# Another order of the buffers in SBUF: w_out, x, queries and keys first, then the gate, value and expert weights and the ring of gated steps

### What is the reference?

```python
# q, k, v: 4 x 8 x 576 x 64 f32
q_s = softmax(q, over the 64); k_s = softmax(k, over the 576)
attn = q_s @ (k_s^T @ v)                          # per batch and head
x = attn as 2304 x 512
x = (sigmoid(x @ w_gate) * (x @ w_val)) @ w_out   # 512 -> 1536 -> 512
e = argmax(x @ route, axis=1); p = softmax(x @ route)[e]   # 8 experts
out = p * (relu(x @ w1[e]) @ w2[e])               # 512 -> 1024 -> 512, at most 576 tokens an expert
```

### What does the change do?

Four areas (w_out with the experts' hidden rows and results; x with the low half of the expert rows; the turned queries with the gathered rows; keys, queries and values with the high half of the expert rows) are declared ahead of the area of the gate, value and expert weights instead of behind it. Everything declared after them, the ring of gated steps first, follows the same total size as before. Which buffers share an area, the instructions, the waits and the transfers are the same.

```diff
         WP, WP2 = FC // 2, 2 * P
+        with ExitStack() as raw_out:
+            wo_raw = sb("wo_raw", [P, FC, D], F32, raw_out)
+        with ExitStack() as moe1_out:
+            wo_lo = sb("wo_lo", [P, FC, D], F32R, moe1_out)
+            wo_hi = sb("wo_hi", [P, FC, D], F32R, moe1_out)
+        hid = sb("hid", [P, FC2, 2 * SLOTS], F32R)
+        y_row = sb("y_row", [P, YC, D])
+        pad = sb("pad_t4", [P, 2 * FC * D - 2 * FC2 * SLOTS - YC * D])
...
+        with ExitStack() as tiles_x:
+            x_hi = sb("x_hi", [P, KC, T], F32R, tiles_x)
+            x_lo = sb("x_lo", [P, KC, T], F32R, tiles_x)
+        xd_lo = sb("xd_lo", [P, KC, SLOTS], F32R)
+        pad = sb("pad_x", [P, 2 * KC * T - KC * SLOTS])
+
+        with ExitStack() as turned:
+            q_T = sb("q_T", [P, KC, 2 * T], F32, turned)
+        xr_buf = sb("xr_buf", [G, GB, D])
+
+        with ExitStack() as kqv:
+            k_buf = sb("k_buf", [G, 2, J, DH], F32, kqv)
+            q_buf = sb("q_buf", [G, 2, J, 2, DH], F32, kqv)
+            v_buf = sb("v_buf", [G, 2, J, DH + 1], F32, kqv)
+        xd_hi = sb("xd_hi", [P, KC, SLOTS], F32R)
+        pad = sb("pad_kqv", [P, 3 * 2 * J * DH + 2 * J * (DH + 1) - KC * SLOTS])
+
         with ExitStack() as raw:
             wg_raw = sb("wg_raw", [P, WP, KC, WP2], F32, raw)
             pad = sb("pad_r0", [P, WP, KC, WP2], F32, raw)
             wv_raw = sb("wv_raw", [P, WP, KC, WP2], F32, raw)
-            pad = sb("pad_r1", [P, WP, KC, WP2], F32, raw)
-            wo_raw = sb("wo_raw", [P, FC, D], F32, raw)
         with ExitStack() as moe1:
             wg_lo = sb("wg_lo", [P, WP, KC, WP2], F32R, moe1)
             wg_hi = sb("wg_hi", [P, WP, KC, WP2], F32R, moe1)
             wv_lo = sb("wv_lo", [P, WP, KC, WP2], F32R, moe1)
             wv_hi = sb("wv_hi", [P, WP, KC, WP2], F32R, moe1)
-            wo_lo = sb("wo_lo", [P, FC, D], F32R, moe1)
-            wo_hi = sb("wo_hi", [P, FC, D], F32R, moe1)
...
-        hid = sb("hid", [P, FC2, 2 * SLOTS], F32R)
-        y_row = sb("y_row", [P, YC, D])
...
-            x_hi = sb("x_hi", [P, KC, T], F32R, tiles_x)
...
-            k_buf = sb("k_buf", [G, 2, J, DH], F32, kqv)
...
         with ExitStack() as first_v:
```

### What does the profiler show before the change?

One profiled execution on the slowest core, in us unless ns is written; L12 is line 12 of the kernel. 1 busy time (PEld: TensorE's weight loads), 2 busy tenths in 40 slices (PEclk: granted clock), 3 DMA queues, 4 the chain that ended last, 5 costly groups with the idle time before them and its releaser, 6 DMA issues.

```text
span 768.7 us, 11439 instructions
## 1 busy us (share of the span) xinstructions
PE 727.6 (95%) x4292; PEld 656.8 (85%) x4292; DVE 382.1 (50%) x849; ACT 292.8 (38%) x507; POOL 270.2 (35%) x240
## 2 busy tenths in 40 slices
PE   1889999999989999999999999999997999999996
PEld 1689999999889988898899989998986998998984
DVE  8745433543377645676444437723862342442532
ACT  2656643113344433543521132432543333433432
POOL 4567641221343332343322232153463442241202
PEclk9999999999999999999999999999999999999998
DMA  9982299900112111121010002222105543351331
GB/s 206 277 277 52 50 121 138 242 6 1 42 40 54 47 35 53 47 47 32 5 38 1 1 1 96 99 52 78 42 1 142 201 107 107 130 169 62 110 123 48
DMA packets 87989, 64.94 MB, mean 84 GB/s; under 512 B 47364, under 2 KB 77576, under 8 KB 87816
## 3 DMA queue, kind: packets, MB, share of 16 engines
q1 hardware_dynamic: 83592, 54.85, 30.2%
q0 software_dynamic: 4352, 9.49, 4.0%
HBM read 49.32 MB, written 15.00 MB: 84 GB/s over the span
## 4 chain that ended last, share of the span: by engine, by line
PE 87%; DVE 5%; DMA 2%; issue 2%; ACT 2%; POOL 1%; SPq 0%; POOLq 0%; DVEq 0%; ACTq 0%
PE val_ps L1083 9%; PE val_ps L1085 9%; PE val_ps L1084 9%; PE gate_ps L1083 8%; PE gate_ps L1085 8%; PE gate_ps L1084 8%; PE acc_ps L1154 7%; PE acc_ps L1156 6%; PE acc_ps L1155 6%; PE acc_ps L1252 3%; PE acc_ps L1251 3%; PE acc_ps L1253 3%; PE attn_ps L1112 1%; DVE k_part L832 1%; PE misc_ps L1130 1%
## 5 line engine op out<-in xcount | busy, mean ns | idle before, releaser
L553 POOL TENSOR_TENSOR h_lo<-h_act,h_hi 128x384 fp32r<-128x384 f32 x72 | 84.7, 1177 | 272.9 <-ACT h_hi L713 272.9
L964 DVE TENSOR_TENSOR h_act<-val_ps,h_act 128x384 f32<-128x384 f32 x72 | 40.0, 556 | 183.6 <-PE val_ps L1085 183.5
L713 ACT ACTIVATE h_hi<-h_act 128x384 fp32r<-128x384 f32 x72 | 37.8, 525 | 241.8 <-DVE h_act L964 241.8
L897 DVE SCALAR_TENSOR_TENSOR product_buf<-row_buf,wr_all 128x512 bf16<-128x512 f32 x144 | 120.8, 882 | 0.6 <-ACT row_buf L685 0.5
L1083 PE MATMUL val_ps<-x_hi,wv_hi 128*128 128x384 f32 x288 | 99.4, 345 | 0.0
L1083 PE MATMUL gate_ps<-x_hi,wg_hi 128*128 128x384 f32 x288 | 98.3, 341 | 0.0
L1085 PE MATMUL val_ps<-x_hi,wv_lo 128*128 128x384 f32 x288 | 97.3, 338 | 0.0
L1084 PE MATMUL val_ps<-x_lo,wv_hi 128*128 128x384 f32 x288 | 96.9, 337 | 0.0
L1085 PE MATMUL gate_ps<-x_hi,wg_lo 128*128 128x384 f32 x288 | 96.8, 336 | 0.0
L1084 PE MATMUL gate_ps<-x_lo,wg_hi 128*128 128x384 f32 x288 | 96.6, 335 | 0.0
L1154 PE MATMUL acc_ps<-wo_hi,h_hi 128*128 128x512 f32 x216 | 89.3, 414 | 0.0
(11 more groups left out here) (187 smaller groups left out, 1493.8 us busy)
## 6 DMA issues: line engine op xcount, KB each, us to landing
w_raw<-in_moe_w SPq DMA_DIRECT2D x36, 512.0 KB, 6.5
k_buf<-in_k SPq DMA_DIRECT2D x16, 288.0 KB, 3.2
q_buf<-in_q SPq DMA_DIRECT2D x32, 144.0 KB, 3.8
v_buf<-in_v SPq DMA_DIRECT2D x32, 144.0 KB, 3.9
moe_rows<-row_buf SPq DMA_DIRECT2D x18, 256.0 KB, 2.2
out_rows<-zeros SPq DMA_DIRECT2D x1, 4608.0 KB, 23.5
wg_raw<-in_moe_w_gate SPq DMA_DIRECT2D x6, 512.0 KB, 8.0
wv_raw<-in_moe_w_val SPq DMA_DIRECT2D x6, 512.0 KB, 7.2
```

Of the source, the lines that this page charges most:

```text
L553: pool.tensor_tensor(h_lo[:, s, :], h_act[:, s, :], h_hi[:, s, :].bitcast(F32), ALU.subtract).then_inc(h_lo_set, 1)
L713: act.activation(h_hi[:, s, :], h_act[:, s, :], ACT.Copy).then_inc(h_hi_set, 1)
L897: dve.scalar_tensor_tensor(out=product_buf[:, x % 2, :], in0=row_buf[:, g, :], scalar=1.0, in1=wr_all[:, e, :], op0=ALU.mult, op1=ALU.mult ...
L964: dve.tensor_tensor(h_act[:, s, :], val_ps[:, 0:T], h_act[:, s, :], ALU.mult).then_inc(gated, 1)
```

### How long did it take before?

| | |
|---|---|
| time, median of 3 runs | 773.35 us (772.22 to 774.32) |
| profiled execution | 770.29 us, span 768.7 us |
| TensorE matmul, weight load | busy 727.6 us (95%), 656.8 us (85%) |
| VectorE, ScalarE, GpSimd | busy 382.1 us (50%), 292.8 us (38%), 270.2 us (35%) |
| chain that ended last | TensorE 87%, VectorE 5%, DMA 2%, ScalarE 2%, issue 2%, GpSimd 1% |
| DMA | 64.94 MB, 84 GB/s over the span |

### What did the forecast say?

TensorE, busy 95% of the span, was taken to bound the kernel. With no instruction, byte or wait added or removed, the terms summed to zero: 773.5 us, with 80% between 767 and 781 us.

### What happened to the run time?

New time over old: 1.004, so close to no change.

The changed kernel takes 774.75 us (median of 22 runs, 772.02 to 776.75) against 771.52 us of the kernel before, timed beside it: ratio 1.004, interval 1.0031 to 1.0049. It is slower by 3.2 us, just more than the 0.3% that the forecast called no change. The profiled execution took 773.72 us.

A forecast was written before the change was run, and what follows sets the result against it.

The forecast's parts named there:

- no change: Whole kernel: time within 0.3% of the kernel before, forecast at 773.5 us; chance 0.48.
- The sum is zero unless an access costs something else at another address: Whole kernel: instructions, bytes, waits and sharing stay, only distances from the front of a partition change; so zero.
- the exception: Any engine's access to a moved buffer: it might cost something else at another address; no pair compared showed this.
- the places showed no price: TensorE weight loads: 188 ns from a ring step, 189 ns from a gate weight, so no price of place.
- 48 bytes past a multiple of 64: Gate, value and expert weights: would start there after the change, behind the attention block's 12,336 bytes.
- the strongest way to slower: Expert output, w2 streamed from a shifted place: 444 matmuls at 23 ns each, some 10 us added, 783 us.
- 553 and 556 ns on VectorE: 384-wide subtraction between even places against product into the shifted ring: no price of place.
- the waits on the key maxima: TensorE's longest waits, at the start, 15.9 and 6.6 us: VectorE's work, so later weight transfers touch none.
- 0.26 for slower: Whole kernel: chance 0.26 of being slower by over 0.3%.

The follow-up runs named there:

- old order, all + 64: The kernel before the change with 64 bytes of padding put in front of everything: 771.92 us, ratio 0.9989 (0.9968 to 1.001).

### Why was the prediction right in its range and wrong in its reason, and what slowed the kernel?

The cause: the change put the weight area 64 bytes off its old distance to the operands that TensorE reads together with it, x in the gated layer and the hidden rows in the experts' second one (w2), and TensorE's matmuls then follow each other a little later. The distance is the start of the streamed operand in a partition less the start of the stationary one, here modulo 512 bytes; it was 0 for both pairs before. A w2 matmul of 512 columns now starts 230.6 ns after the one ahead instead of 227.6, a gate or value matmul of 384 columns in a tile of tokens without attention 175.7 instead of 174.4. With each matmul paired with its own from the kernel before, that is +1.23 us for w2, +1.25 for gate and value, +0.3 for the rest, 2.7 us of the 3.2 measured; about 0.4 more is granted clock that the runs differ in. With keys, queries and values alone put back behind the weights, which restores the distances and leaves w_out, x and the queries exchanged, such a tile and w2 are at the values of before to the hundredth of a microsecond, and the kernel took 770.56 us, ratio 0.999 (0.9976 to 1.0003). With 64 bytes of padding put ahead of the weights in that kernel, w2 went back to 231.6 ns, gate and value lost 1.19 us over the six tiles (spread otherwise, 175.0 ns in a tile without attention), and the mean time went up by 1.1 us, 1.9 us at equal clock.

Point by point:

- "The sum is zero unless an access costs something else at another address." Right as a frame, and the exception was the case.
- The forecast held that the places showed no price because a weight load took 188 ns from the ring of gated steps and 189 ns from the gate weights, which began at different remainders (64 and 0 modulo 128 in the built kernel). This step failed. Both are lengths of weight loads that run beside the matmuls, and those of the gate weights overlap each other as well: in the timeline of the kernel before, two of 0.19 us start at 399.88 and 400.05 us, while a matmul of 0.33 us starts every 0.17 or 0.18 us. After the change the two lengths stand at 190 and 188 ns. The price stands in the time from one matmul's start to the next. A hint of it was in the trace already: 233.3 ns for w_out streamed against the ring, 64 bytes off, and 226.7 ns for w2 streamed against the hidden rows at distance 0, both 512 columns. It is no more than a hint, since no run put w_out and the ring at distance 0.
- It compared one operand with another. What counted here was the pair: with everything moved by 64 bytes together, a tile without attention took the same 78.14 us and a chunk of 24 w2 matmuls the same 5.44 us.
- It had the weights start 48 bytes past a multiple of 64. In the built kernel they start 64 bytes past a multiple of 128. The size was wrong, that they lose their old place was right.
- It named w2 streamed from a shifted place as the strongest way to slower and priced it at 23 ns for each of 444 matmuls (the trace has 448), some 10 us. That w2 would be slower was right, and there the size was wrong: 3 ns and 1.2 us. The 23 ns were the difference of two mean lengths, 414 and 391 ns; the 414 is that of the first of each three matmuls of a ring step with w_out, and the other two took 395. The gated layer, which costs as much again, was not in the sum.
- VectorE and TensorE's waits indeed did not change: 553 and 556 ns on VectorE as before, the waits on the key maxima 15.7 and 6.6 us, and still none on a weight transfer.

The measured 774.75 us lay inside the range of 767 to 781 us and 1.25 us from the 773.5 forecast. That it came so near is partly luck: 773.5 came from three executions with a median of 773.35, while 22 executions of the kernel before have 771.52. What failed is "no change", which had 0.48 against 0.26 for slower, by a small margin: 0.4% where 0.3% was the limit.

The weight loads overlap the matmuls (188 ns each, with a gate or value matmul every 174.4 ns in a tile without attention before the change), and still the time from matmul to matmul went with how far apart the two operands lie: 227.5 or 227.6 ns for w2 at distance 0, 230.6 to 233.7 at the others. Why it does is not shown; no run took the weight load or the other engines' traffic away. Gate and value at the same distance of -64 took 175.7 ns with the change and 175.0 with the keys put back and 64 bytes more. The ring, which ScalarE, VectorE and GpSimd fill meanwhile, lies at another distance from the weights in these two (0 and 64 modulo 512), and how much of the price is the ring's is open. Open too is why the same distance gives 228.9 ns in some chunks and 233.3 in others, and why +64 helped the gate and value matmuls (173.75 ns) while -64 hurt w2 (233.7) in one and the same kernel.

### What carries over to other kernels?

In this kernel, where TensorE was busy 95% of the span, the relative places of streamed and stationary operands were part of the time, up to 3% of a matmul (w2: 226.7 against 233.3 ns), and an unrelated buffer of odd size put ahead of them, the keys, queries and values, shifted it. Before weighing a change of layout, work out for each pair the distance in bytes (here modulo 512, the largest step that all had in common) and look at the times from start to start in the timeline of an undisturbed stretch, and over the whole kernel, not at mean lengths. What would be worth trying next is w_out and the ring at distance 0: if their 648 matmuls went from 233.4 to 226.7 ns, that would be 4.3 us, an estimate from these two times that no run has tested. And compare the granted clock of the executions before reading a difference of a microsecond or two as the change's.

### What did the runs show of the hardware that was not expected?

- Moving all operands by 64 bytes together changed nothing: a tile without attention took 78.14 us and a chunk of w2 5.44 us in both kernels. Moving one against the other by 64 moved a w2 matmul from 226.7 to 228.9 or 233.3 ns, by 6.1 ns on the mean in the old order.
- The times from start to start settled at values that hold for whole chunks of 24 w2 matmuls: 226.7 ns at distance 0, and 228.9 or 233.3 ns at +64, the same to a tenth in the change and in the kernel with the keys put back and 64 bytes more. A tile without attention (the fifth) repeated to 0.01 us between different kernels with the same distances (78.13 to 78.14 us in three).
- The mean granted clock of one kernel's executions (old order, all + 64) went from 0.988 to 0.997, which by itself would be about 7 us of 770; the times of these 12 executions went from 767.85 to 773.1 us.
